# Attention, Mish layer and SoLU layer on one core: weight splits moved in attention, one table load named anew, and the layer-norm gain applied on the centred tile

**Profiler page.** The page is one execution under the profiler, slowest core; times in us unless marked ns, Lnnn a source line. Parts: engine busy times, 40 slices in busy tenths (PEclk is TensorE's granted clock), DMA queues, the critical chain, the costliest instruction groups (busy, mean ns, idle before and its releaser), DMA issues.

```text
span 682.0 us, 8567 instructions
## 1 busy us (share of the span) xinstructions
PE 664.9 (97%) x3480; PEld 553.6 (81%) x3480; DVE 244.6 (36%) x484; ACT 237.4 (35%) x436; POOL 37.3 (5%) x33
## 2 busy tenths in 40 slices
PE   6998999999999999999999999998999999999998
PEld 5886888888888899888888888886888888888886
DVE  0796333241111311411114112137554554645452
ACT  2687334322222322222222222223453443525332
POOL 0000000000000000000000008038000000000000
PEclk9999999999999999999999999998999999999999
DMA  8942333200000000000000003001000000000001
GB/s 332 416 187 90 99 103 102 68 1 0 1 0 1 1 1 1 2 0 1 0 1 1 0 1 103 21 4 59 16 16 32 16 31 17 16 32 16 31 16 46
DMA packets 9397, 32.06 MB, mean 47 GB/s; under 512 B 1296, under 2 KB 1424, under 8 KB 8848
## 3 DMA queue, kind: packets, MB, share of 16 engines
q1 hardware_dynamic: 9360, 31.53, 12.9%
HBM read 26.81 MB, written 4.72 MB: 46 GB/s over the span
## 4 chain that ended last, share of the span: by engine, by line
PE 91%; DVE 3%; DMA 3%; ACT 1%; issue 1%; DVEq 0%
PE bank L289 24%; PE bank L291 24%; PE bank L290 24%; PE bank L416 5%; PE bank L415 5%; PE bank L417 5%; DMA kvt<-kv_pairs 3%; PE bank L430 2%; PE bank L306 2%; PE bank L320 1%; PE bank L330 1%; DVE ms L683 0%; DVE xs_lo L660 0%; DVE xs_lo L749 0%; DVE lnv L797 0%
## 5 line engine op out<-in xcount | busy, mean ns | idle before, releaser
L713 DVE TENSOR_TENSOR g_lo<-gb,g_hi 128x512 fp32r<-128x512 f32 (+1 forms) x80 | 54.8, 684 | 282.4 <-ACT g_hi L509 282.4
L502 ACT ACTIVATE gb<-bank 128x512 f32<-128x512 f32 (+1 forms) x80 | 44.4, 555 | 277.7 <-PE bank L291 277.7
L289 PE MATMUL bank<-g_hi,wout_hi 128*128 128x512 f32 (+1 forms) x320 | 119.6, 374 | 1.2 <-DVE g_lo L713 1.2
L289 PE MATMUL bank<-xs_hi,win_hi 128*128 128x512 f32 (+1 forms) x320 | 119.9, 375 | 0.2
L291 PE MATMUL bank<-g_hi,wout_lo 128*128 128x512 f32 (+1 forms) x320 | 119.0, 372 | 0.0
L291 PE MATMUL bank<-xs_hi,win_lo 128*128 128x512 f32 (+1 forms) x320 | 118.5, 370 | 0.0
L290 PE MATMUL bank<-xs_lo,win_hi 128*128 128x512 f32 (+1 forms) x320 | 117.9, 369 | 0.0
L290 PE MATMUL bank<-g_lo,wout_hi 128*128 128x512 f32 (+1 forms) x320 | 117.9, 368 | 0.0
L289 PEld LDWEIGHTS bank<-g_hi,wout_hi 128*128 128x128 f32 x320 | 60.3, 188 | 11.7 <-issue 1.6
L291 PEld LDWEIGHTS bank<-g_hi,wout_lo 128*128 128x128 f32 x320 | 60.3, 188 | 11.7
L289 PEld LDWEIGHTS bank<-xs_hi,win_hi 128*128 128x128 f32 x320 | 60.3, 188 | 11.6 <-DVE xs_lo L660 1.5
(11 more groups left out here) (71 smaller groups left out, 668.9 us busy)
## 6 DMA issues: line engine op xcount, KB each, us to landing
stage<-w_in SPq DMA_DIRECT2D x12, 512.0 KB, 3.6
stage<-w_out SPq DMA_DIRECT2D x12, 512.0 KB, 3.6
kvt<-kv_pairs SPq DMA_DIRECT2D x8, 640.0 KB, 11.5
qs<-qt SPq DMA_DIRECT2D x4, 1152.0 KB, 9.5
out<-ot SPq DMA_DIRECT2D x18, 256.0 KB, 2.0
kvt<-kv_pairs SPq DMA_DIRECT2D x8, 512.0 KB, 12.3
ident<-ident_in SPq DMA_DIRECT2D x1, 64.0 KB, 9.2
gn<-g_norm SPq DMA_DIRECT2D x1, 0.5 KB, 8.6
```

Of the source, the lines that this page charges most:

```text
L289: nc.tensor.matmul(dst, w_hi, x_hi, start=start, stop=False)
L502: nc.scalar.activation(gb[s % 2][:, 0:n], h_ps[s % 4][:, 0:n], ACT.Mish).then_inc(g_done, 1)
L713: vec.tensor_tensor(g_lo[s % 2][:, 0:n], gb[s % 2][:, 0:n], g_hi[s % 2][:, 0:n], ALU.subtract).then_inc(glo_done, 1)
```

**Old kernel.**

| what | value |
|---|---|
| time, median of 3 (lowest to highest) | 683.76 us (683.42 to 684.58) |
| profiled execution: its own time | 683.8 us |
| its span, first to last instruction | 682.0 us |
| TensorE matmuls busy | 664.9 us, 97% |
| VectorE busy | 244.6 us, 36% |
| ScalarE busy | 237.4 us, 35% |
| GpSimd busy | 37.3 us, 5% |
| mean granted TensorE clock | 0.997 of full speed |
| TensorE's waits, all told: on kv_pairs loads | 5.6 us in 2 |
| on the first `lnv` | 2.9 us in 1 |
| on `xk`, at the transposes | 2.5 us in 3 |
| on `g_lo` | 1.2 us in 1 |
| on the first load of q | 1.1 us in 1 |

**Reference program.**

```python
# attention: batch 4, heads 8, seq 576, head_dim 64
kv = einsum('bhsd,bhse->bhde', k, v)
out = einsum('bhsd,bhde->bhse', q, kv)
x = out / sqrt(mean(out * out, -1) + 1e-6) * g_norm          # -> x: 2304 x 512
# layer 1: 512 -> 2048 -> 512
h = x @ w_in
x = (h * tanh(softplus(h))) @ w_out                          # Mish
# layer 2: 512 -> 1024 -> 512
h = x @ w_in2
solu = h * softmax(h)
ln = (solu - mean(solu)) / sqrt(var(solu) + 1e-6) * g_ln     # over the 1024 columns
y = ln @ w_out2
```

**Change tried.** Attention: the first loads of x into layer 1's split tiles start one tile earlier (tile 7). The weight splits come after tiles 5 and 11, and the third one behind the last tile, on both engines. The table set that is preloaded before the first gate is named `mish`, not `mish_and_others`, and the first gate stands one X copy earlier in ScalarE's order. Layer 2: `g_ln` comes as a 128x1024 tile, and `centre` writes `lnv = (solu - mean) * g_ln` without the root; the reciprocal root is finished in `finish_rstd` and multiplied in by ScalarE when it copies the output product out. `w2_out` is then split without a gain, by ScalarE and VectorE in place of GpSimd. The next SoLU waits for the square of the one before it (`var_done`).

```diff
--- before.py
+++ after.py
@@ -53,12 +53,14 @@
 for _b in range(2, B):
     for _c in range(KC):
         KV_AT.setdefault(STARTS[_b] - KC + _c, []).append((_b, _c))
-XP_AT = 2 * STARTS[1]
-SPLIT_AT = {XP_AT - 2: 0, XP_AT + KC + 1: 1, XP_AT + KC + 3: 2}
+XP_AT = 2 * STARTS[1] - 1
+SPLIT_AT = {XP_AT - 2: 0, XP_AT + KC: 1}
+NSPLIT = len(SPLIT_AT) + 1
 
 
 ORDER = ([("in", 0)] + [x for n in range(U1 - 1) for x in (("in", n + 1), ("out", n))] + [("out", U1 - 1)]
          + [("in2", n) for n in range(U2)] + [("out2", n) for n in range(U2)])
+UW = len(ORDER) - U2
 RMS_EPS = 1e-6
 LN_EPS = 1e-6
 SOFTMAX_EPS = 1e-9
@@ -77,7 +79,8 @@
         X = sb("X", [P, KC, T])
         stage = [sb(f"stage{n}", [P, UNIT]) for n in range(2)]
         gn = sb("gn", [P, 1])
-        gl = sb("gl", [P, NC2])
+        gl = sb("gl", [P, F2])
+        rstd = sb("rstd", [P, 4])
         rms_eps = sb("rms_eps", [P, 1])
         ln_eps = sb("ln_eps", [P, 1])
         xs_hi = sb("xs_hi", [P, KC, TB], F32R)
@@ -148,12 +151,15 @@
 
 
         gains = sem("gains")
+        gl_dma = sem("gl_dma")
+        w2_hi_done = sem("w2_hi_done")
+        w2_used = sem("w2_used")
+        final_rstd = sem("final_rstd")
         consts_set = sem("consts_set")
         kv_in = [[sem(f"kv_in{b}_{c}") for c in range(KC)] for b in range(B)]
         q_in = [sem(f"q_in{b}") for b in range(B)]
         stage_in = [sem(f"stage_in{n}") for n in range(2)]
         stage_used = sem("stage_used")
-        wscaled = sem("wscaled")
         whi = sem("whi")
         ident_dma = sem("ident_dma")
         kv_mm = sem("kv_mm")
@@ -197,7 +203,7 @@
         ot_done = sem("ot_done")
         out_dma = [sem(f"out_dma{n}") for n in range(2)]
 
-        STATS = 5
+        STATS = 4
         block = ctx.enter_context(nc.Block())
 
         @block.sync
@@ -206,7 +212,9 @@
 
                 kind, n = ORDER[u]
                 w = {"in": w_in, "out": w_out, "in2": w2_in, "out2": w2_out}[kind]
-                if u >= 2:
+                if u >= UW + 2:
+                    sp.wait_ge(w2_used, u - UW - 1)
+                elif u >= 2:
                     sp.wait_ge(stage_used, u - 1)
                 sp.dma_start(stage[u % 2][:, :], w[:, n * UNIT:(n + 1) * UNIT]).then_inc(stage_in[u % 2], 16)
 
@@ -222,11 +230,13 @@
                 sp.dma_start(qs[n][:, :, :], qt[b]).then_inc(q_in[b], 16)
                 if b == 0:
                     sp.dma_start(gn[:, :], g_norm).then_inc(gains, 16)
-                    sp.dma_start(gl[:, :], g_ln).then_inc(gains, 16)
                     sp.dma_start(ident[:, :], ident_in).then_inc(ident_dma, 16)
                 if b >= 1:
                     load_unit(b - 1)
-            for u in range(B - 1, len(ORDER)):
+            for u in range(B - 1, UW):
+                load_unit(u)
+            sp.dma_start(gl[:, :], g_ln).then_inc(gl_dma, 16)
+            for u in range(UW, len(ORDER)):
                 load_unit(u)
 
             def store(i, n):
@@ -246,23 +256,16 @@
             nc.gpsimd.memset(ln_eps[:, :], LN_EPS).then_inc(consts_set, 1)
             for n in range(2):
                 nc.gpsimd.memset(kvb[n][:, :, :], 0.0).then_inc(consts_set, 1)
-            pool.wait_ge(gains, 32)
+            pool.wait_ge(gains, 16)
             nc.gpsimd.tensor_scalar(gn4[:, :], gn[:, :], -4.0, 0.0, ALU.mult, ALU.add).then_inc(gain_set, 1)
             unit = [2 * U1]
             pool.wait_ge(stage_used, 2 * U1)
 
-            def split_unit(hi, lo, n, gain=None):
+            def split_unit(hi, lo, n):
 
                 u = unit[0]
                 raw = stage[u % 2]
                 pool.wait_ge(stage_in[u % 2], 16 * (u // 2 + 1))
-                if gain is not None:
-                    half = UNIT // 2
-                    for a in range(2):
-                        nc.gpsimd.tensor_scalar(raw[:, a * half:(a + 1) * half], raw[:, a * half:(a + 1) * half],
-                                                gain[:, 2 * n + a:2 * n + a + 1], 0.0, ALU.mult, ALU.add
-                                                ).then_inc(wscaled, 1)
-                    pool.wait_ge(wscaled, 2 * (n + 1))
                 cols = slice(n * UNIT, (n + 1) * UNIT)
                 nc.gpsimd.tensor_scalar(hi[:, cols], raw[:, :], 1.0, 0.0, ALU.mult, ALU.add).then_inc(whi, 1)
                 pool.wait_ge(whi, u + 1)
@@ -276,11 +279,6 @@
                     if n == 0:
                         pool.wait_ge(h_done, NS - NJ // 2)
                     split_unit(w2in_hi, w2in_lo, n)
-                else:
-                    if n == 0:
-                        pool.wait_ge(gains, 32)
-                        pool.wait_ge(h_done, NS)
-                    split_unit(w2out_hi, w2out_lo, n, gl)
 
         @block.tensor
         def _(pe):
@@ -341,7 +339,7 @@
                     if s == 0:
                         pe.wait_ge(kv_sb, 2 * B)
                     elif 2 <= s < 4:
-                        pe.wait_ge(att_x, NT)
+                        pe.wait_ge(att_x, NT - 3 + s)
                     elif s >= 4:
                         pe.wait_ge(g_done, s - 3)
                 for c in chunks:
@@ -436,7 +434,7 @@
                 if chunks[0] == 0:
                     pe.wait_ge(lt_lo_done, t + 1)
                     if first:
-                        pe.wait_ge(stage_used, 2 * U1 + 2 * U2)
+                        pe.wait_ge(w2_used, U2)
                     else:
                         pe.wait_ge(ot_done, t - 1)
                 for c in chunks:
@@ -554,20 +552,21 @@
                 if t in SPLIT_AT:
                     split_unit(SPLIT_AT[t])
             first_root(NT - 1)
-            nc.scalar.preload_act_table_set("mish_and_others")
+            split_unit(NSPLIT - 1)
+            nc.scalar.preload_act_table_set("mish")
             keep_x(NT - 3)
-            keep_x(NT - 2)
             gate(0)
             g_part(0)
+            keep_x(NT - 2)
             keep_x(NT - 1)
-            split_unit(len(SPLIT_AT))
+            split_unit(NSPLIT)
             for s in range(1, NS - 1):
                 if s % NJ == 1 and s > NJ:
                     keep_acc(s // NJ - 1)
                 gate(s)
                 g_part(s)
-                if len(SPLIT_AT) + s < 2 * U1:
-                    split_unit(len(SPLIT_AT) + s)
+                if NSPLIT + s < 2 * U1:
+                    split_unit(NSPLIT + s)
             gate(NS - 1)
 
 
@@ -605,17 +604,30 @@
 
             def keep_y(t, n, first=False):
                 act.wait_ge(y_done, t + 1)
+                act.wait_ge(final_rstd, t + 1)
                 if not first:
                     act.wait_ge(out_dma[n], 8 * (t - n))
-                nc.scalar.activation(ot[n][:, :], y_ps[n], ACT.Copy).then_inc(ot_done, 1)
+                nc.scalar.activation(ot[n][:, :], y_ps[n], ACT.Copy, scale=rstd[:, t % 4:t % 4 + 1]).then_inc(ot_done, 1)
+
+            def w2_part(n):
+                u = UW + n
+                act.wait_ge(stage_in[u % 2], 16 * (u // 2 + 1))
+                if n == 0:
+                    act.wait_ge(h_done, NS)
+                nc.scalar.activation(w2out_hi[:, n * UNIT:(n + 1) * UNIT], stage[u % 2][:, :], ACT.Copy
+                                     ).then_inc(w2_hi_done, 1)
 
             xt_part(0, 0, True)
             g_part(NS - 1)
             xt_part(1, 1, True)
             nc.scalar.preload_act_table_set("natural_log_exp_and_others")
+            w2_part(0)
+            w2_part(1)
             soft(0, 0, True)
             keep_acc(NB - 1)
             xt_part(2, 0)
+            w2_part(2)
+            w2_part(3)
             variance(0, 0)
             soft(1, 1)
             lt_part(0, 0, True)
@@ -763,6 +776,7 @@
                 dve.wait_ge(stat, t * STATS + 2)
                 if not first:
                     dve.wait_ge(ln_done, t)
+                    dve.wait_ge(var_done, t)
                 vec.scalar_tensor_tensor(out=solu.rearrange("p (a f) -> p a f", a=2), in0=h3_ps[n],
                                          scalar=st[:, 3:4], in1=e3.rearrange("p (a f) -> p a f", a=2),
                                          op0=ALU.mult, op1=ALU.mult, accum_out=st[:, 4:5]).then_inc(solu_done, 1)
@@ -777,7 +791,17 @@
                                             lt_hi[n][:, 4 * a:4 * a + 4, :], ALU.subtract)
                 ins.then_inc(lt_lo_done, 1)
 
-            def norm(t, n, first=False):
+            def centre(t, n, first=False):
+
+                dve.wait_ge(mu_done, t + 1)
+                if first:
+                    dve.wait_ge(gl_dma, 16)
+                else:
+                    dve.wait_ge(t_done, t)
+                vec.scalar_tensor_tensor(out=lnv[:, :], in0=solu[:, :], scalar=tiny[:, n, 5:6], in1=gl[:, :],
+                                         op0=ALU.add, op1=ALU.mult).then_inc(ln_done, 1)
+
+            def finish_rstd(t, n):
 
                 st = tiny[:, n, :]
                 dve.wait_ge(rstd_done, t + 1)
@@ -787,28 +811,34 @@
```

(33 more changed lines are left out.)

**Estimate beforehand.** TensorE is busy 97% of the span, so only its idle gaps and slow stretches can be won. The terms -2.8 - 4.5 + 0.8 = -6.5 us gave 677.3 us, range 675.6 to 679.8.

**Effect.** The kernel now needs 0.85% less time.

| | before | after |
|---|---|---|
| median, us | 683.74 | 677.47 (677.03 to 677.81, 5 runs) |
| profiled execution: its own time / its span, us | 683.8 / 682.0 | 677.8 / 676.0 |
| ratio to before | | 0.9915, 95% interval 0.9901 to 0.9929 |

The account below looks back on a forecast made before the run.

Parts of the forecast that it names:

- end of attention: End of attention: waits for normalised tiles nearly vanish and the extra table load goes; 2.8 of 3.47 us gained.
- wait for the first normalised tile and slow clock behind it: Start of layer 2: TensorE's 2.94 us wait and about 1.6 us of lower clock both go, 4.5 us gained.
- new wait before the first output product: Start of layer 2: two weight splits on VectorE delay the second SoLU; TensorE waits about 0.8 us.
- Start of layer 2: Layer 2's first centred tile is ready near 469 us, before TensorE reaches the transposes, so 4.5 us go.
- The slow clock: Behind layer 2's first wait: granted clock of 0.93 over 23 us costs about 1.6 us, which goes.
- The strongest way to the other side: Layer 2's second tile 5 us or more late, clock falls, attention wins nothing: about 685 us; chance of slower 0.02.

**Why the prediction was right.**

The main cause: TensorE, busy 97% of the time, lost three stretches to chains of small work on the other engines, and the change took that work off the chains. The largest piece, 4.4 us, was the wait for the first normalised tile of layer 2 with the slow clock behind it; 3.0 us were the waits at the end of attention. The kernel went from 683.74 to 677.47 us, where 677.3 us had been forecast. In the two profiled executions the span fell by 6.0 us, which is the sum of these terms:

| term | forecast, us | measured on the traces, us |
|---|---|---|
| end of attention | -2.8 | -3.04 |
| wait for the first normalised tile and slow clock behind it | -4.5 | -2.9 and about -1.5 |
| new wait before the first output product | +0.8 | +0.74 |
| input loads, before the change acts | 0 | +0.68 |

The change's own terms come to -6.7 us, where -6.5 us had been forecast. That the time came within 0.2 us of the forecast is partly luck, as the loads at the start, which have nothing to do with the change, moved TensorE's work by up to 1.1 us from one trace to another.

**End of attention, right.** The prediction said that TensorE's 1.4 and 0.9 us waits for normalised tiles came from two weight splits in VectorE's order, that the 1.2 us wait before the first down product came from a second table load, and that not all of it would come back. With only the split places put back (and the first loads of x with them), the stretch from the first key-value product of batch 2 to the start of layer 2 took 1.60 us more; with only the table set's name put back, 1.44 us more, and a 1.28 us load stood again before the gate. Together they are the 3.04 us that separate the two kernels. The first gate's place, one copy earlier in ScalarE's order, was not undone alone, and its share of this stays open. A little more came back than the 2.8 us forecast, since the split moved behind the last tile cost TensorE nothing: the first down product started without a wait. The Trainium skill, "ScalarE: Activation LUTs", section "What ACT_TABLE_LOAD costs", gives about 1.28 us for a load, which the trace has too (1.28 us), and a further drain of about 1.38 us for every switch; no such drain shows here, as the next X copy starts 0.01 us after the load has ended, and the edit was worth 1.44 us and not 2.7.

**Start of layer 2, right in size, right in mechanism, with one part left out.** The prediction said that the tile for the first transposes would be ready before TensorE comes to them if it no longer waited for the root. It was ready 1 us ahead of them. Two things had made the old wait of 2.94 us, and the prediction named one: the root's chain ahead of the tile, but not GpSimd's weight splits, which slowed VectorE. With the attention part alone, layer 2 took 224.5 us from its first up product on (its run had no slow clock). With the tile centred early but GpSimd still splitting it took 223.3 us; with GpSimd idle but the tile behind the root, 224.1 us; with both, 222.3 us. So centring early is the larger part, worth 1.2 us beside GpSimd and 1.8 us without it; GpSimd's leaving is worth 0.4 us with the late tile and 0.9 us with the early one. The two help each other: either alone leaves a wait before the first output product, of 1.23 us with the tile early and 1.05 us with GpSimd idle. The figures for GpSimd are net. With the tile late and GpSimd idle the wait at the transposes fell from 2.97 to 1.26 us, but the splits that VectorE and ScalarE took over gave most of it back. Centring early removed the wait at the transposes with GpSimd still at work, so the prediction's reason for this wait holds without the part that it left out. The sign of GpSimd's share was in the trace before: the normalised tile took 1.64 us there and 0.81 us in later tiles, when GpSimd was idle.

**The slow clock, right for that trace but not a fixed cost.** The prediction took the 1.6 us behind the wait as lost in every run. In 14 further runs of the kernel before, the mean granted clock was 0.997 in eight, which took 683.69 us on average, and 1.000 in six, which took 682.62 us. The removed wait is worth about 1.1 us more in the runs in which the clock falls, and nothing more in the others. The five runs of the kernel before behind the median of 683.74 us took 683.42 to 684.58 us, like the runs in which it falls (683.12 to 684.31) and unlike the others (682.43 to 682.80). Against a run without the slow clock the gain is about 5 us.

**The new wait, right in size, its cause only in part shown.** The prediction put 0.8 us on two weight splits that delay the second row maximum. 0.74 us was measured. With the row maximum ahead of both splits the wait was still 0.60 us, so it is not the maximum's place: that order only traded 0.76 us of idle time of VectorE behind the maximum for 0.62 us ahead of it, and the splits, 2.35 us of its work, lie ahead of the low parts in both. The rows of that order speak for the splits: the second tile's exponential was read out at 469.51 us, and VectorE came out of the splits only at 470.54. Whether the wait would go with the splits gone from VectorE and GpSimd idle stays open. With the splits given back to GpSimd the wait grew to 1.23 us, as VectorE was slowed.

**The strongest way to the other side** (685 us) needed the second tile's chain to be 5 us late, the clock to fall, and the second table load to stay. It did not come near: the new wait was 0.74 us, the clock stayed at 1.00 across it, and the load was gone.

**What to carry to other kernels.**

When the busiest engine is over 95% busy, list its few waits and ask for each what stands in order on the engine that ends it: a split that could run later, a table load named wrongly, a factor that could be multiplied in after the product. A factor per row (here the reciprocal root) commutes with the product and the transposes, so it needs to be ready only when the result is copied out; a tile can be sent on as soon as its mean is known. When work moves from GpSimd to VectorE, add up VectorE's whole order up to the next tile that TensorE needs; reordering it gains only the idle time that it fills, 0.14 us here.

**What the runs showed of the hardware.**

- An idle stretch of TensorE of nearly the same length does not always bring the clock down. After 2.94 us in the trace before it stood at half of full speed until 477 us; after 2.97 us, with the attention part alone, at full speed. Over whole runs with this wait the mean granted clock was 0.997 in ten of 18 and 0.999 or 1.000 in eight (14 of the kernel before, four with attention alone). The 25 runs of the six kernels whose traces have no wait over 1.3 us in layer 2 had 0.999 or 1.000, without exception. What decides between the two outcomes of the long wait is not shown.
- VectorE and GpSimd slow each other on tiles in SBUF. A centring of 128x1024, which reads two large tiles, took 2.45 us beside GpSimd's subtraction and 1.28 us alone, and a 128x1 step took 2.27 us and ended with GpSimd's instruction. The normalised tile of the kernel before, which reads one large tile, took 1.64 us beside GpSimd and 0.81 us alone. GpSimd's two multiplies of 128x512 took 2.63 us beside the centring and the subtraction behind it, and 1.37 us in the kernel before, beside copies out of PSUM. A row maximum of PSUM kept its 1.2 us. The Trainium skill, "SBUF — State Buffer", section "Who interferes with whom", says that a VectorE instruction with two SBUF inputs contends with a GpSimd instruction that reads SBUF, and calls the port pair that they share "an exclusive lock". The trace agrees: the 128x1 step, begun 0.15 us behind GpSimd's subtraction, ended within 0.01 us of it.
- The start of the first key-value product of batch 2 moved between 25.55 and 26.62 us over the eight traces, with no relation to what was changed; that is a sixth of the whole gain, and traces are best compared from a mark behind the input loads.
